# Attention with pooled and tile items mixed, and a routing search with its matmul operands exchanged

### What is the reference?

```python
out = out_up + out_local                      # [4, 8, 576, 64] -> x [2304, 512]
logits = x @ w_gate
for idx in argsort(-logits.flatten()):        # a row goes to the first open expert
    tok, e = idx // E, idx % E
    if assigned[tok] >= 0 or counts[e] >= N // E: continue
    assigned[tok] = e; counts[e] += 1
out[mask_e] = maximum(x[mask_e] @ w1[e], 0) @ w2[e]
h = out @ w_in
y = (maximum(h, 0) + alpha * minimum(h, 0)) @ w_out
```

### What does the change do?

The items are put in another order: the pooled items of batch b+1 each follow a tile item of batch b, from the second on. The transposes and pooling of a batch are placed by where its pooled items begin, and `odT` gets a second buffer. Fills ahead of a flip are made for the first items only. The order of loads and stores on the queue is another, and the k half of the first load is issued by ScalarE. The first eight weight blocks are loaded before the last three stores of rows. In the routing the comparison's result is the stationary operand (128 columns of it, of which the first 32 or 64 count) and the choice is moved; the place found is subtracted within the comparison, and the room of each expert is compared directly.

```diff
@@ -26,10 +26,15 @@
     def __init__(self, B, HP, NT, LAG, RING):
-        NI = HP + NT
-        items = [("pooled", b, x) if x < HP else ("local", b, x - HP) for b in range(B) for x in range(NI)]
+        items = [("pooled", 0, x) for x in range(HP)]
+        for b in range(B):
+            for x in range(NT):
+                items.append(("local", b, x))
+                if b + 1 < B and 1 <= x <= HP:
+                    items.append(("pooled", b + 1, x - 1))
         NU = len(items)
         self.items = items
+        self.at = {item: u for u, item in enumerate(items)}
         self.steps = []
...
@@ -61,12 +63,15 @@
                 self.steps.append(("apply", t - 1, 0))
-            if 0 <= b < B - 1:
-                first, last = QK_AT[b > 0][s]
-                for n in range(first, last):
-                    qk(b + 1, n // 4, all_four[n % 4:n % 4 + 1])
-            if 0 <= b < B - 1 and 3 <= s < 9:
-                self.steps.append(("pool_v", b + 1, s - 3))
+            for b in range(1, B):
+                opens = self.at["pooled", b, 0]
+                n = t - (opens - LAG - 2)
+                if 0 <= n < 2 * HP:
+                    qk(b, n // 2, all_four[2 * (n % 2):2 * (n % 2) + 2])
+                n = t - (opens - 2)
+                if 0 <= n < 6:
+                    self.steps.append(("pool_v", b, n))
...
@@ -146,7 +150,7 @@
     pdT = sb("pdT", [HALF, 2, 2, 2, SD], F32)
-    odT = sb("odT", [128, HP, SD], F32)
+    odT = sb("odT", [128, 2, HP, SD], F32)
     xs = sb("xs", [T, 2, DM], F32)
...
@@ -193,13 +197,16 @@
+    def load_half(e, dst, src, b, half):
+        heads = slice(half * H // 2, (half + 1) * H // 2)
+        for r in range(R):
+            e.dma_start(dst[:, r, heads], src[b, heads, r * T:(r + 1) * T].rearrange("h p d -> p h d")
+                        ).then_inc(qk_in[half], 16)
     def load_qk(e, b, half):
-        heads = slice(half * H // 2, (half + 1) * H // 2)
-        for dst, src in ((qn, q), (kn, k)):
-            for r in range(R):
-                e.dma_start(dst[:, r, heads], src[b, heads, r * T:(r + 1) * T].rearrange("h p d -> p h d")
-                            ).then_inc(qk_in[half], 16)
+        load_half(e, qn, q, b, half)
+        load_half(e, kn, k, b, half)
...
@@ -221,34 +228,33 @@
-    def sync(e):
-        load_qk(e, 0, 0)
+    def sync(e, first_weights):
+        load_half(e, qn, q, 0, 0)
         load_qk(e, 0, 1)
         load_v(e, 0)
+        load_next_qk(e, 1, 0)
         e.wait_ge(pads_made, 4)
         e.dma_start(wg[:], w_gate.rearrange("(c p) e -> p c e", p=128)).then_inc(wg_in, 16)
-        load_next_qk(e, 1, 0)
         load_next_qk(e, 1, 1)
         for b in range(B):
+            load_next_qk(e, b + 2, 0)
             if b + 1 < B:
                 load_windows(e, b + 1)
-            load_next_qk(e, b + 2, 0)
             for j in range(2):
             load_next_qk(e, b + 2, 1)
-            for j in range(2, 4):
-                store_x(e, b, j)
+            store_x(e, b, 2)
             if b + 2 < B:
                 load_v(e, b + 2)
-            for j in range(4, NT):
+            if b == B - 1:
+                first_weights(e)
+            for j in range(3, NT):
                 store_x(e, b, j)
-        for s in x_stored:
-            e.wait_ge(s, 16 * (B * NT // 2))
...
@@ -315,7 +321,7 @@
         bank = pF[PLAN.place["flip", u, g] % RING]
-        if g == 0:
+        if g == 0 and u < HP + 2:
             pe_fill(bank, 1)
...
@@ -343,7 +349,7 @@
                     last = nc.tensor.matmul(bank[64 * g:64 * g + 64, 0:SD], vd[:, b % 2, 2 * x + g, r, :],
-                                            pdT[:, u % 2, g, r, :], start=(r == 0), stop=(r == 1),
+                                            pdT[:, x % 2, g, r, :], start=(r == 0), stop=(r == 1),
                                             skip_group_check=True)
...
@@ -468,11 +474,11 @@
         if j == 0:
-            wait_emptied(e, "apply", u - 1, 0)
+            wait_emptied(e, "apply", AT["pooled", b, HP - 1], 0)
         nc.vector.tensor_tensor(
             pO.rearrange("p (c m r) -> p c m r", c=HP, r=FACTOR),
-            odT[:, :, j * T // FACTOR:(j + 1) * T // FACTOR].unsqueeze(3).to_broadcast([128, HP, T // FACTOR, FACTOR]),
+            odT[:, b % 2, :, j * T // FACTOR:(j + 1) * T // FACTOR].unsqueeze(3).to_broadcast([128, HP, T // FACTOR, FACTOR]),
             ALU.add).then_inc(summed, 1)
...
@@ -531,7 +538,9 @@
     def scalar(e):
+        load_half(e, kn, k, 0, 0)
         e.wait_ge(pads_made, 2)
+        nc.scalar.copy(consts["spare_act"][:], kT[0:1, 0, 0, 0:1])
         for kind, u, x in STEPS:
...
@@ -540,17 +549,18 @@
                 e.wait_ge(flipped, PLAN.flipped("flip", u, x))
-                if ITEMS[u][2] >= 2:
-                    e.wait_ge(flipped, PLAN.flipped("apply", u - 2, 0))
-                nc.scalar.copy(pdT[:, u % 2, x].rearrange("p r m -> p (r m)"),
+                _, b, hp = ITEMS[u]
+                if b * HP + hp >= 2:
+                    e.wait_ge(flipped, PLAN.flipped("apply", AT["pooled", b - (hp < 2), (hp - 2) % HP], 0))
+                nc.scalar.copy(pdT[:, hp % 2, x].rearrange("p r m -> p (r m)"),
                                pF[PLAN.place["flip", u, x] % RING][0:HALF, 0:2 * SD]).then_inc(emptied_act, 1)
             elif kind == "apply" and pooled:
-                b = ITEMS[u][1]
+                _, b, hp = ITEMS[u]
                 e.wait_ge(flipped, PLAN.flipped("apply", u, 0))
-                if b >= 1:
-                    e.wait_ge(summed, b * NT)
-                nc.scalar.copy(odT[:, ITEMS[u][2], :], pF[PLAN.place["apply", u, 0] % RING][:, 0:SD]).then_inc(emptied_act, 1)
+                if b >= 2:
+                    e.wait_ge(summed, (b - 1) * NT)
+                nc.scalar.copy(odT[:, b % 2, hp, :], pF[PLAN.place["apply", u, 0] % RING][:, 0:SD]).then_inc(emptied_act, 1)
             elif kind == "flip_x":
...
@@ -951,10 +971,10 @@
                 for t in range(NT):
-                    last = nc.tensor.matmul(pR[0:E, 0:radix], choice[:, t, :], at_least[i // 2][:, t, :],
+                    last = nc.tensor.matmul(pR[0:T, 0:E], flat_onehot[:, t * radix:t * radix + T], choice[:, t, :],
                                             start=(t == 0), stop=(t == NT - 1))
             else:
-                last = nc.tensor.matmul(pR[0:T, 0:radix], f["ones"][0:E, :], enough[:, 0:radix], start=True, stop=True)
+                last = nc.tensor.matmul(pR[0:T, 0:E], f["row_sum"][radix][:], enough[:], start=True, stop=True)
         elif i == 2 * LEVELS:
...
@@ -1157,22 +1178,24 @@
             l = i // 2
-            radix, above = RADIX[l], RADIX[l - 1]
-            here = place[:, l % 2, :]
+            radix = RADIX[l]
             if i % 2 == 0:
-                if l > 0:
-                    do(v.tensor_scalar(any_v[:, 0:above], pR[0:T, 0:above], 0.0, None, ALU.is_gt, ALU.add, accum_out=reach[:]))
-                    do(v.tensor_scalar(here, place[:, (l - 1) % 2, :], reach[:], float(radix), ALU.subtract, ALU.mult))
-                    do(v.tensor_tensor(here, here, digits[:, l, :], ALU.add))
                 each = [T, NT, radix]
-                ask(v.tensor_tensor(at_least[l], bc(here, 2, each), bc(f["digit_at"][:, 0:radix], 1, each), ALU.is_ge))
+                if l == 0:
+                    ask(v.tensor_tensor(at_least[l], bc(share[:], 2, each), bc(f["share_at"][radix][:], 1, each), ALU.is_ge))
+                    do(v.tensor_scalar(place[:], share[:], float(radix), None, ALU.mult))
+                else:
+                    do(v.tensor_reduce(reach[:], pR[0:T, 0:E], AX.X, ALU.max))
+                    ask(v.scalar_tensor_tensor(at_least[l], bc(share[:], 2, each), reach[:],
+                                               bc(f["share_at"][radix][:], 1, each), ALU.subtract, ALU.is_ge))
+                    do(v.tensor_scalar(place[:], share[:], reach[:], float(radix), ALU.subtract, ALU.mult))
+                if l < LEVELS - 1:
+                    do(v.tensor_tensor(share[:], place[:], digits[:, l + 1, :], ALU.add))
             else:
-                ask(v.tensor_scalar(enough[:, 0:radix], pR[0:E, 0:radix], cap8[:], None, ALU.is_ge))
+                ask(v.tensor_tensor(enough[:], pR[0:T, 0:E], room[:], ALU.is_ge))
         elif i == 2 * LEVELS:
-            above = RADIX[LEVELS - 1]
-            do(v.tensor_scalar(any_v[:, 0:above], pR[0:T, 0:above], 0.0, None, ALU.is_gt, ALU.add, accum_out=reach[:]))
-            here = place[:, (LEVELS - 1) % 2, :]
+            do(v.tensor_reduce(reach[:], pR[0:T, 0:E], AX.X, ALU.max))
+            here = place[:]
             do(v.tensor_scalar(over_t[:], here, reach[:], 0.0, ALU.subtract, ALU.is_ge), wait=False)
...
@@ -1212,10 +1235,8 @@
             do(v.tensor_tensor(free[:], free[:], gone[:], ALU.subtract), wait=False)
-            do(v.scalar_tensor_tensor(penalty[:], sel[:], CLOSED, penalty[:], ALU.mult, ALU.add), wait=False)
```

(91 more changed lines are left out.)

### Where does the old version spend its time?

One profiled execution on the slowest core, in us unless ns is written; L12 is line 12 of the kernel. 1 busy time (PEld: TensorE's weight loads), 2 busy tenths in 40 slices (PEclk: granted clock), 3 DMA queues, 4 the chain that ended last, 5 costly groups with the idle time before them and its releaser, 6 DMA issues.

```text
span 946.7 us, 19340 instructions
## 1 busy us (share of the span) xinstructions
PE 883.0 (93%) x7228; PEld 785.6 (83%) x7228; DVE 646.4 (68%) x1818; ACT 329.5 (35%) x1041; POOL 144.0 (15%) x182
## 2 busy tenths in 40 slices
PE   7999999982299999999999999999999999999996
PEld 7688878771298889999899989898898998999995
DVE  4475858448778976877787766667777877775432
ACT  2666777733154143123214211331241142143111
POOL 4653736310100010010011001100100110020001
PEclk9589999775599999999999999999999999999998
DMA  7666471014453340212213020302122130231000
GB/s 161 150 145 173 103 173 49 19 52 134 136 166 114 100 141 2 89 55 90 90 35 113 1 90 26 111 13 90 52 90 85 37 112 1 90 109 37 1 1 34
DMA packets 122629, 77.29 MB, mean 82 GB/s; under 512 B 64232, under 2 KB 105192, under 8 KB 122536
## 3 DMA queue, kind: packets, MB, share of 16 engines
q1 hardware_dynamic: 119368, 65.83, 25.2%
q0 software_dynamic: 3168, 10.23, 3.4%
HBM read 66.59 MB, written 9.44 MB: 80 GB/s over the span
## 4 chain that ended last, share of the span: by engine, by line
PE 86%; DVE 7%; ACT 3%; issue 2%; DMA 1%; SPq 1%; POOL 0%; DVEq 0%; ACTq 0%; POOLq 0%
PE banks L936 22%; PE banks L937 20%; PE banks L938 20%; PE banks L954 3%; PE banks L258 3%; PE banks L307 2%; PE banks L359 2%; PE banks L270 2%; PE banks L330 2%; ACT prob L527 2%; PE banks L945 1%; PE banks L301 1%; PE banks L980 1%; PE banks L345 1%; PE banks L371 1%
## 5 line engine op out<-in xcount | busy, mean ns | idle before, releaser
L1446 ACT CAST hid<-act 128x256 fp32r<-128x256 f32 (+1 forms) x128 | 55.5, 434 | 326.5 <-DVE act L1275 326.5
L936 PE MATMUL banks<-xy,win 128*128 128x256 f32 (+1 forms) x480 | 143.9, 300 | 0.0
L938 PE MATMUL banks<-xy,win 128*128 128x256 f32 (+1 forms) x480 | 142.1, 296 | 0.0
L937 PE MATMUL banks<-xy,win 128*128 128x256 f32 (+1 forms) x480 | 142.0, 296 | 0.0
L1273 DVE TENSOR_SCALAR neg<-banks,alph 128x256 f32<-128x256 f32 (+1 forms) x128 | 66.1, 517 | 93.7 <-PE banks L938 81.5
L936 PE MATMUL banks<-wout,hid 128*128 128x512 f32 x288 | 116.2, 403 | 0.5 <-DVE hid L1281 0.5
L937 PE MATMUL banks<-wout,hid 128*128 128x512 f32 x288 | 113.4, 394 | 0.0
L938 PE MATMUL banks<-wout,hid 128*128 128x512 f32 x288 | 112.8, 392 | 0.0
L1481 POOL DMA_INDIRECT rows<-x_rows,id_new x24 | 23.2, 966 | 514.6 <-DVE id_new L1240 509.7
L936 PEld LDWEIGHTS banks<-xy,win 128*128 128x128 f32 x480 | 91.2, 190 | 4.9
L937 PEld LDWEIGHTS banks<-xy,win 128*128 128x128 f32 x480 | 91.2, 190 | 3.9
(11 more groups left out here) (202 smaller groups left out, 1892.9 us busy)
## 6 DMA issues: line engine op xcount, KB each, us to landing
raw<-in_moe_w SPq DMA_DIRECT2D x128, 256.0 KB, 3.3
qn<-in_q SPq DMA_DIRECT2D x48, 96.0 KB, 2.5
kn<-in_k SPq DMA_DIRECT2D x48, 96.0 KB, 2.5
vn<-in_v SPq DMA_DIRECT2D x4, 1152.0 KB
x_rows<-xs SPq DMA_DIRECT2D x24, 192.0 KB, 2.4
raw<-in_moe_w_in SPq DMA_DIRECT2D x16, 256.0 KB, 3.2
raw<-in_moe_w_out SPq DMA_DIRECT2D x16, 256.0 KB, 3.8
vw<-in_v SPq DMA_DIRECT2D x16, 204.0 KB
```

Of the source, the lines that this page charges most:

```text
L936: nc.tensor.matmul(out_ap, a_hi, b_hi, start=start, stop=False)
L937: nc.tensor.matmul(out_ap, a_lo, b_hi, start=False, stop=False)
L938: return nc.tensor.matmul(out_ap, a_hi, b_lo, start=False, stop=stop)
L1446: nc.scalar.copy(hid[:, (FC + j) % 3, 0, 0:CHUNK[k]], act[:, j % 2, 0:CHUNK[k]]).then_inc(h_hi, 1)
```

### How long did it take before?

| | |
|---|---|
| median of 3 runs | 953.35 us (952.63 to 963.37) |
| span of the profiled execution | 946.7 us |
| TensorE busy | 883.0 us, 93% |
| VectorE, ScalarE, GpSimd busy | 646.4, 329.5, 144.0 us |
| attention | 0 to about 210 us |
| first routing, gather | about 210 to 260 us |
| eight passes | about 260 to 946 us |

### What was expected?

TensorE was taken to bound attention, and the expert matmuls, left alone, the passes. Fills 8, dealing out with the clock 5, loads and stores 2 and first routing 1 took 16 us off 953.35: 937.5 us, range 923 to 951.

### Did it help?

Change in run time: +4.8%.

The changed kernel takes 1000.57 us (996.69 to 1008.2, 4 runs) against 952.99 us before (949.3 to 963.37, 4 runs): 1.048 times as long, 95% interval 1.040 to 1.057. It is slower, where 937.5 us were forecast.

The account below looks back on a forecast made before the run.

Parts of the forecast that it names:

- Dealing the pooled items out moves work and removes none: Attention: spreading pooled items ends stretches where four in a row leave TensorE to ScalarE; 5 us, together with the clock's fall.
- the clock's fall at the end of attention: Ahead of the last tile items: clock 0.76 instead of 1 costs about 6 us over 26; thought to go, within 5 us.
- The removed fills are worth up to 11 us, 8 taken: Attention: 34 of 40 fill matmuls removed, each 0.33 us of TensorE's order; full worth only where TensorE had no wait.
- The strongest way to the other side: Mixed stretch of attention: without fills the clock falls, 25 us of work at half speed cost 25 us; slower by over 2%: 0.04.
- Routing: no change on TensorE: Routing: matmuls of 165 and 176 ns, 48 times over, mean no TensorE change; VectorE's savings give nothing in the passes.
- First routing with the earlier weight blocks: First routing, ahead of the passes: a gain of 1 us with the weight blocks loaded earlier.
- The new order of loads and stores: Attention: loading q and k ahead of the windows and storing with less in front saves part of waits like 2.39 us; 2 us.
- All of the change lies ahead of the first pass: Whole kernel: the entire forecast gain of 16 us lies before the first pass, with nothing gained in the passes.

### Why was the prediction wrong?

The changed kernel takes 1000.6 us against 953.0 before. The main cause is that the new order of items puts the transposes of a pair of heads directly ahead of the pooled score that needs their pooled sums. TensorE then waits some 2.3 us at each of the 12 pooled items of the later batches, 29.7 us in all against 1.5 before, and with these gaps its granted clock in attention is 0.65 instead of 0.86. Attention ends 66 us later, at 276.5 us. Moving the transposes one step earlier, and nothing else, brought these waits to 1.5 us, the clock to 0.79, the end of attention to 221.6 us and the kernel to 941.2 us. The new routing gives back about 17 us.

Point by point:

- **"Dealing the pooled items out moves work and removes none", and takes TensorE's stretches behind ScalarE away (5 us forecast).** This is the step that failed: a gain of 5 us was put where 66 were lost. The prediction read which engine had how much to do, and compared sums; it put the distance between a pair's transposes and its score at nothing, and did not follow one pair of heads through the new list: transposes at the end of step t, two copies (0.46 and 0.41 us), two poolings (0.75 and 0.74), the score at the start of step t + 1. The diff has this distance in one line, `opens - LAG - 2`, beside `scores` at `t + LAG`. Even with the waits gone, attention ended at 221.6 us, within what the old order shows from execution to execution (210.1 to 230.2 with the same attention). With the new routing in both, the mixed order took 941.2 us and the old one 938.0: the mixed order has given no measurable gain. Nor did the clock's fall at the end of attention go: with the waits gone it was 0.73 from 168 us to the end, where the kernel before had 0.79 from 168 to 210 us.
- **The removed fills are worth up to 11 us, 8 taken.** Wrong in size. With the same 34 fills left out of the kernel before, in its old order, it took 956.95 us, ratio 1.005 (0.9999 to 1.010): no gain. A fill's 0.33 us in TensorE's order was right as a duration and wrong as a price, since it came with no account of what the clock does without it: over whole executions its median was 0.927 without these fills and 0.938 with them.
- **The strongest way to the other side: without fills the clock falls, 965 us.** The clock did fall, for much more than 25 us of work, and mainly from another cause: with all fills back in the changed kernel it took 993.9 us (two runs near 981, two near 1008) and the waits were still 29.5 us. (The forecast's own 937.5 and 25 us make 962.5, not 965.) Taking the waits away with the fills still gone raised the clock from 0.65 to 0.79. Of the 54 us that this brought, 21 were idle time and 33 clock. The Trainium skill, TensorE: Matmul & The Clock Gate, section "HAM oscillation — how this bites in real kernels", describes a kernel whose TensorE is throttled anew after each of its waits; by that rule gaps between groups of matmuls cost more than their own length, and this case's runs agree, with 33 us beside 21. The trace differs in how: the clock did not fall anew at each wait but stayed at its lower level through most of the stretch from 32 to 120 us, busy stretches of 8 us included.
- **Routing: no change on TensorE, since a small matmul lasts 165 or 176 ns.** Wrong, in the kernel's favour: the passes became 16.6 us shorter. The duration of one matmul says little where they are pipelined; from the last expert product ahead of a block of small matmuls to the second one behind it, the starts lay 0.18 to 0.19 us further apart with weights of 8 columns or 8 rows, at 84 places in the passes. With only the weights of the old routing widened to 128 by 128, the passes fell from 697.8 to 685.1 us; with the whole new routing in the old kernel, to 679.9 us and the kernel to 938.0 us. The Trainium skill, TensorEngine Tiling (Array Packing), section "Key Properties", says that changing the tiling mode, not just the tile, drains TensorE. By that rule a small weight block between full ones is paid for on both of its sides, and the timelines agree, with about 0.1 us more ahead of the small matmuls and as much behind them; that it is the mode and not another effect of the block's size, no run here shows.
- **First routing with the earlier weight blocks: 1 us.** From the end of attention to the first ids it is 37.3 instead of 38.8 us. The size is about right; that the weight blocks did it isn't shown, since with the new routing alone, and no block earlier, this stretch was 38.5 us, and in the kernel before, with its fills left out, 39.5.
- **The new order of loads and stores: 2 us.** Not tested by itself. ScalarE's waits on stores of rows were 8.0 us in three before and 5.8 in one after, so the forecast's 2 us may lie in this, but of the three only one stands in the chain of work that ended last, with 2.3 us. The one after goes with the new order: the first of the last three stores was issued at 272.2 us, right behind the eight weight blocks, and took 6.2 us to land, against 2.0 for the last. The wait for it ended at 278.5 us, 2 us behind the end of attention, so it doesn't bear on the 66.
- **All of the change lies ahead of the first pass.** Wrong, by the 16.6 us above.

Open: what the fills do in the mixed order without waits. With all fills the kernel with the earlier transposes took 943.5 us, without them 941.2, and the runs of the first lie 40 us apart.

### What carries over to other kernels?

When a pipeline's order is changed, follow one item through the new list from producer to consumer and count the steps between them against the latency of what lies there; sums of busy time can't show a distance that has become too short. A wait of TensorE is to be priced above its length, since its clock may fall with it: here 21 us of idle time went with 33 us of clock. Where small matmuls are strewn among full ones, pad their stationary operand to 128 by 128 and read the gain from the distance of the starts around them, not from the durations.

### What did the runs show of the hardware that was not expected?

- A load of weights of 8 columns (83 ns) or 8 rows (90 ns) is no cheaper in the stream than one of 128 by 128 (95 ns): it costs 0.18 us more around it, once for 18 matmuls as for one.
- The granted clock of the same attention, instruction for instruction, was 0.86 in one execution and 0.76 in another between 24 and 210 us, and attention ended at 210.1 and 230.2 us. In the changed kernel, with waits of at most 2.9 us each and 34 fills fewer, it was 0.65 between 24 and 276 us; with the waits alone taken away 0.79.
